# Attention into two expert layers on one core: value products in 16-bit pieces, spread transfers, and a first dense chunk turned by row blocks

### What does this kernel compute?

```python
def attn(q, k, v, n_sink=4, window=128):        # q, k, v: 4 x 8 x 768 x 64
    scores = q @ k.T / sqrt(D)
    keep = is_sink | in_window                   # first 4 keys, or the last 128
    a = softmax(where(keep, scores, -1e9))
    return a @ v

def moe(x, ...):                                 # x: 3072 x 512, 8 experts of 512 x 1024 x 512
    logits = x @ w_gate + modality_bias[modality_id]
    e_idx = argmax(logits)
    gate_w = softmax(logits)[e_idx]
    for e in range(8):                           # every token goes to one expert
        h = relu(x[mask] @ w1[e])
        out[mask] = gate_w[mask] * (h @ w2[e])

def dense(x, w_in, w_out):                       # 512 x 2048 x 512
    h = x @ w_in
    return (h * clip(h + 3, 0, 6) / 6) @ w_out

out = dense(moe(attn(q, k, v)))                  # all float32
```

### Which lines change?

1. The turned probabilities are written as an fp16 high part (ScalarE, all units) and an fp16 rest (VectorE, which subtracts the high part from PSUM). The values are split by GpSimd into three bf16 parts in four dependent steps. Each fp32 value product becomes five 16-bit products. The sinks' turned probabilities go to a tile of their own, in fp32.
2. The sync engine issues the row clearing and the loads of a pair one at a time, each after a given number of scores.
3. TensorE reads one plan word for each expert tile, with the tile's number of halves and the number of experts begun in it; w1_low and w2_low are advanced by J1 beforehand to match. In a tile with one half the first product has 128 columns and not 256.
4. In the first dense chunk each block of 128 rows is transposed when it has been gated, and the first product waits for the split of one chunk of the contraction at a time.

```diff
         v_raw = sf("v_raw", [P, 2, 2, BLOCKS, D])
-        v_one = sf("v_one", [P, 2, 2, BLOCKS, DV])
+        v_one = [sf(f"v_one{q}", [P, 2, 2, BLOCKS, DV], BF16) for q in range(3)]
+        v_rest = sf("v_rest", [P, 2, BLOCKS, D])
         v_band = sf("v_band", [64, PAIRS, SUNK, DV])
...
         p_sink = sf("p_sink", [P, 2, 4, 32])
-        pt = sf("pt", [P, BLOCKS, 4 * P])
+        pt_hi = sf("pt_hi", [P, BLOCKS, 4 * P], FP16)
+        pt_lo = sf("pt_lo", [P, BLOCKS, 4 * P], FP16)
+        sink_t = sf("sink_t", [P, P])
         f.close()
                 for i in range(PAIRS - 2):
-                    for r in range(2 * i, 2 * i + 2):
-                        fill(r)
+                    sp.wait_ge(scores, 2 * BLOCKS * i + 4)
+                    fill(2 * i)
+                    sp.wait_ge(scores, 2 * BLOCKS * i + 6)
                     load_v(i + 2)
+                    sp.wait_ge(scores, 2 * BLOCKS * i + 8)
+                    fill(2 * i + 1)
+                    if 4 <= i < 4 + KC + J1 // 2:
+                        sp.wait_ge(scores, 2 * BLOCKS * i + 10)
+                        load_first(i - 4)
                     if i + 3 < PAIRS:
                         load_pair(i + 3)
-                    if 4 <= i < 4 + KC + J1 // 2:
-                        load_first(i - 4)
                 for r in range(2 * (PAIRS - 2), FILLS):
...
                     pool.wait_ge(pv_done, (i - 1) * BLOCKS)
-                nc.gpsimd.tensor_copy(v_one[:, i % 2, :, :, 0:D], v_raw[:, i % 2]).then_inc(v_ready, 1)
+                parts = [piece[:, i % 2, :, :, 0:D] for piece in v_one]
+                nc.gpsimd.tensor_copy(parts[0], v_raw[:, i % 2]).then_inc(v_step, 1)
+                pool.wait_ge(v_step, 3 * i + 1)
+                nc.gpsimd.tensor_tensor(v_rest[:], v_raw[:, i % 2], parts[0], ALU.subtract).then_inc(v_step, 1)
+                pool.wait_ge(v_step, 3 * i + 2)
+                nc.gpsimd.tensor_copy(parts[1], v_rest[:]).then_inc(v_step, 1)
+                pool.wait_ge(v_step, 3 * i + 3)
+                nc.gpsimd.tensor_tensor(parts[2], v_rest[:], parts[1], ALU.subtract).then_inc(v_ready, 1)
...
-            def copy_turned(t):
+            def columns(u):
+                return 2 * P if u == 0 else 4 * P
+            def high_turned(t):
                 i, u = t // BLOCKS, t % BLOCKS
                 act.wait_ge(turned, t + 1)
-                if i >= 1:
-                    act.wait_ge(pv_done, t - BLOCKS + 1)
-                nc.scalar.copy(pt[:, u, :], pt_bank[t % 2][:]).then_inc(copied_act, 1)
+                if t < UNITS:
+                    if i >= 1:
+                        act.wait_ge(pv_done, t - BLOCKS + 1)
+                    nc.scalar.copy(pt_hi[:, u, 0:columns(u)], pt_bank[t % 2][:, 0:columns(u)]).then_inc(pt_high, 1)
+                if u == 0 and i >= 1:
+                    if i >= 2:
+                        act.wait_ge(pair_summed, i - 1)
+                    nc.scalar.copy(sink_t[:], pt_bank[t % 2][:, 2 * P:3 * P]).then_inc(sink_copied, 1)
             def band_attention():
-                for t in range(UNITS + 1):
+                for t in range(UNITS + 2):
                     if t < UNITS:
                         exp(t)
-                    if t > 0 and (t - 1) % BLOCKS in BY_ACT:
-                        copy_turned(t - 1)
+                    if t > 0:
+                        high_turned(t - 1)
...
-            def copy_first(i):
-                t = i * BLOCKS
-                lo, hi = 0 if i < PAIRS else 2 * P, 3 * P if i > 0 else 2 * P
-                dve.wait_ge(turned, t + 1)
-                if i >= 1:
+            def low_turned_probs(t):
+                u = t % BLOCKS
+                w = 2 * P if u == 0 else 4 * P
+                dve.wait_ge(pt_high, t + 1)
+                if t >= BLOCKS:
                     dve.wait_ge(pv_done, t - BLOCKS + 1)
-                    dve.wait_ge(pair_summed, i - 1)
-                nc.vector.tensor_copy(pt[:, 0, lo:hi], pt_bank[t % 2][:, lo:hi]).then_inc(copied_dve, 1)
-            def copy_third(i):
-                t = i * BLOCKS + 3
-                dve.wait_ge(turned, t + 1)
-                if i >= 1:
-                    dve.wait_ge(pv_done, t - BLOCKS + 1)
-                nc.vector.tensor_copy(pt[:, 3, :], pt_bank[t % 2][:]).then_inc(copied_dve, 1)
+                if u == 0 and t > 0:
+                    dve.wait_ge(sink_copied, t // BLOCKS)
+                nc.vector.tensor_tensor(pt_lo[:, u, 0:w], pt_bank[t % 2][:, 0:w], pt_hi[:, u, 0:w],
+                                        ALU.subtract).then_inc(pt_low, 1)
...
                     i, u = t // BLOCKS, t % BLOCKS
-                    if u == 2:
-                        copy_first(i)
-                    elif u == 4 and i >= 1:
+                    if 2 <= t < UNITS + 2:
+                        low_turned_probs(t - 2)
+                    if u == 4 and i >= 1:
                         normalize(i - 1)
-                    elif u == 5 and t < UNITS:
-                        copy_third(i)
                 dve.wait_ge(pair_out, PAIRS)
             link(nc.vector.tensor_scalar(r_tile[:, 3], iota_k[:], ends[:, NE - 1:NE], None, ALU.is_lt))
-            link(nc.vector.tensor_tensor(plan[:, 5 * ETILES:6 * ETILES], r_tile[:, 0], r_tile[:, 3], ALU.add))
+            link(nc.vector.tensor_tensor(r_tile[:, 0], r_tile[:, 0], r_tile[:, 3], ALU.add))
+            nc.vector.scalar_tensor_tensor(plan[:, 5 * ETILES:6 * ETILES], r_tile[:, 0], float(2 * NE), r_tile[:, 2],
+                                           ALU.mult, ALU.add)
             link(nc.vector.tensor_tensor(cmp, tile_no, of_expert(begins), ALU.is_equal))
...
             dve.sem_inc(h_low_ready, J1)
+            dve.sem_inc(w1_low, J1)
+            dve.sem_inc(w2_low, J1)
             dve.wait_ge(routed, 1)
...
                     last = nc.vector.tensor_scalar(yg[:, r, :], yd[:, r, :], gate[:, bass.ds(m * SUB + r, 1)], None, ALU.mult)
-                last.then_inc(yd_gated, 1)
+                    if isinstance(m, int) and m == 0:
+                        last.then_inc(first_gated, 1)
+                if not (isinstance(m, int) and m == 0):
+                    last.then_inc(yd_gated, 1)
                 n = 0
...
                     for kb in ((0,) if u == 0 else (u - 1, u)):
-                        last = nc.tensor.matmul(dst, pt[:, u, n * P:(n + 1) * P], v_one[:, i % 2, a, kb, :],
-                                                start=u == 0, stop=False, skip_group_check=True)
+                        for step, (p, q) in enumerate(((pt_hi, 0), (pt_hi, 1), (pt_hi, 2), (pt_lo, 0), (pt_lo, 1))):
+                            last = nc.tensor.matmul(dst, p[:, u, n * P:(n + 1) * P], v_one[q][:, i % 2, a, kb, :],
+                                                    start=u == 0 and step == 0, stop=False, skip_group_check=True)
                         n += 1
...
             def sink_values(i):
-                pe.wait_ge(copied_dve, len(BY_DVE) * (i + 1) + 1)
+                pe.wait_ge(sink_copied, i + 1)
                 if i == 0:
...
                     rows = slice(32 * a, 32 * a + SROWS)
-                    last = nc.tensor.matmul(o_bank[a][:, 2 * DV:BLOCKS * DV], pt[rows, 0, 2 * P:3 * P],
+                    last = nc.tensor.matmul(o_bank[a][:, 2 * DV:BLOCKS * DV], sink_t[rows, :],
                                             v_band[rows, i].rearrange("p u d -> p (u d)"),
...
-            def up(k, j, before):
-                pe.wait_ge(w1_low, before * J1 + j + 1)
+            def up(k, j, begun, halves):
+                pe.wait_ge(w1_low, begun * J1 + j + 1)
                 if j == 0:
...
                     for w, x in ((w1_hi, xe_hi), (w1_hi, xe_lo), (w1_lo, xe_hi)):
-                        last = nc.tensor.matmul(bank[j % 2][:, 0:TE], w[:, c, j * P:(j + 1) * P], x[:, c, :],
+                        last = nc.tensor.matmul(bank[j % 2][:, 0:halves * P], w[:, c, j * P:(j + 1) * P], x[:, c, 0:halves * P],
                                                 start=n == 0, stop=n == 3 * KC - 1)
...
             with pe.Fori(0, ETILES) as k:
-                before = plan_at(pe, 2, k, 0, NE - 1)
-                size = plan_at(pe, 5, k, 0, TE // P)
+                word = plan_at(pe, 5, k, 0, 2 * NE * (TE // P) + NE)
+                size = (word >> (2 * NE).bit_length() - 1).with_bounds(min_val=0, max_val=TE // P)
+                begun = (word & (2 * NE - 1)).with_bounds(min_val=0, max_val=NE)
                 for halves in (TE // P, 1):
                     with pe.If(size == halves):
-                        up(k, 0, before)
+                        up(k, 0, begun, halves)
                         for j in range(1, J1):
-                            up(k, j, before)
+                            up(k, j, begun, halves)
                             if j == J1 - 1:
                                 turn_rows(k + 1)
-                            down(k, j - 1, before, halves)
```

(54 more changed lines are left out.)

### Where does the old version spend its time?

The page is one execution under the profiler, slowest core; times in us unless marked ns, Lnnn a source line. Parts: engine busy times, 40 slices in busy tenths (PEclk is TensorE's granted clock), DMA queues, the critical chain, the costliest instruction groups (busy, mean ns, idle before and its releaser), DMA issues.

```text
span 1152.2 us, 17895 instructions
## 1 busy us (share of the span) xinstructions
PE 1092.3 (95%) x6224; PEld 908.2 (79%) x6225; DVE 410.7 (36%) x1032; ACT 377.7 (33%) x742; POOL 139.8 (12%) x167
## 2 busy tenths in 40 slices
PE   6999999939999999999959999999999999999998
PEld 4777777728899889998847887887887887887886
DVE  4645555481222252222435433223223223223222
ACT  4555555611211151112524432222222222222222
POOL 4001000555000030000323231001001000000000
PEclk9999999968999999999979999999999999999999
DMA  8567670526921115111221012002001000001000
GB/s 244 165 216 239 201 232 35 218 94 240 395 77 36 36 55 200 36 36 36 72 65 28 1 37 73 1 1 73 1 1 55 18 0 36 0 0 37 1 1 36
DMA packets 44419, 95.92 MB, mean 83 GB/s; under 512 B 7376, under 2 KB 11472, under 8 KB 43856
## 3 DMA queue, kind: packets, MB, share of 16 engines
q1 hardware_dynamic: 40368, 82.14, 20.9%
q0 software_dynamic: 4000, 13.11, 3.5%
HBM read 54.35 MB, written 40.89 MB: 83 GB/s over the span
## 4 chain that ended last, share of the span: by engine, by line
PE 87%; DVE 3%; POOL 3%; DMA 2%; issue 2%; ACT 2%; SPq 1%; POOLq 1%; DVEq 0%; ACTq 0%
PE banks L1438 22%; PE banks L1424 21%; PE banks L1372 12%; PE banks L1385 11%; PE banks L1237 7%; PE banks L1199 5%; PE banks L1218 5%; POOL x_sorted L608 1%; PE banks L1306 1%; DMA xe<-x_sorted 1%; PE banks L1411 1%; PE banks L1360 1%; PE banks L1248 1%; DVE g_lo L1166 1%; DVE g L1163 1%
## 5 line engine op out<-in xcount | busy, mean ns | idle before, releaser
L1163 DVE SCALAR_TENSOR_TENSOR g<-relu,banks 128x512 f32<-128x512 f32 x96 | 66.1, 688 | 287.5 <-ACT relu L765 287.5
L765 ACT ACTIVATE relu<-banks,three 128x512 f32<-128x512 f32 x96 | 66.2, 690 | 295.3 <-PE banks L1424 295.3
L1438 PE MATMUL banks<-w_out_hi,g_hi 128*128 128x512 f32 x384 | 152.8, 398 | 2.9 <-DVE g_lo L1166 2.9
L1424 PE MATMUL banks<-yt_hi,w_in_hi 128*128 128x512 f32 x384 | 150.1, 391 | 1.5 <-DVE yt_lo L1145 1.5
L1424 PE MATMUL banks<-yt_hi,w_in_lo 128*128 128x512 f32 x384 | 149.9, 390 | 0.0
L1424 PE MATMUL banks<-yt_lo,w_in_hi 128*128 128x512 f32 x384 | 149.9, 390 | 0.0
L1438 PE MATMUL banks<-w_out_lo,g_hi 128*128 128x512 f32 x384 | 149.7, 390 | 0.0
L1438 PE MATMUL banks<-w_out_hi,g_lo 128*128 128x512 f32 x384 | 149.5, 389 | 0.0
L1372 PE MATMUL banks<-xe_hi,w_hi 128*128 128x256 f32 x448 | 128.6, 287 | 4.4 <-DVE xe_lo L1102 2.7
L1372 PE MATMUL banks<-xe_lo,w_hi 128*128 128x256 f32 x448 | 127.7, 285 | 0.0
L1372 PE MATMUL banks<-xe_hi,w_lo 128*128 128x256 f32 x448 | 127.7, 285 | 0.0
(11 more groups left out here) (184 smaller groups left out, 1598.2 us busy)
## 6 DMA issues: line engine op xcount, KB each, us to landing
qk_raw<-in_qk_t SPq DMA_DIRECT2D x16, 778.0 KB, 5.2
w_raw<-in_w SPq DMA_DIRECT2D x24, 512.0 KB, 7.2
x_sorted<-zeros SPq DMA_DIRECT2D x20, 512.0 KB, 7.5
xe<-x_sorted SPq DMA_DIRECT2D x14, 512.0 KB, 4.0
y_sorted<-ye SPq DMA_DIRECT2D x14, 512.0 KB, 3.0
v_raw<-in_v SPq DMA_DIRECT2D x16, 384.0 KB, 9.1
x_plain<-x_all SPq DMA_DIRECT2D x4, 1536.0 KB, 12.9
out_y<-od SPq DMA_DIRECT2D x6, 1024.0 KB, 4.3
```

Source lines behind the costliest of these rows:

```text
L765: nc.scalar.activation(relu3[:, j % 2, :], bank[j % 2][:], ACT.Relu, bias=three[:]).then_inc(f_relu, 1)
L1163: nc.vector.scalar_tensor_tensor(g6[:, j % 2, :], relu3[:, j % 2, :], 6.0, bank[j % 2][:], ALU.min, ALU.mult).then_inc(g6_ready, 1)
L1424: last = nc.tensor.matmul(bank[j % 2][:], w[:, c, j * P:(j + 1) * P], y[:, p, c, :], start=n == 0, stop=n == 3 * KC - 1)
L1438: last = nc.tensor.matmul(bank[4 + r][:], g[:, j % 2, r * P:(r + 1) * P], w[:, j, :], start=j == 0 and n == 0, stop=j == J2 - 1 and n == 2)
```

### How long did it take before?

| | before |
|---|---|
| time, median of 3 | 1156.16 us (1154.22 to 1156.25) |
| profiled execution | 1153.9 us, span 1152.2 us, granted clock 0.978 |
| TensorE busy | 1092.3 us (95%) |
| VectorE busy | 410.7 us (36%) |
| ScalarE busy | 377.7 us (33%) |
| GpSimd busy | 139.8 us (12%) |
| attention, roughly | 10 to 211 us |
| routing and scatter, roughly | 211 to 260 us |
| experts, roughly | 260 to 588 us |
| dense layer, roughly | 588 to 1152 us |

### Did it help?

New time over old: 0.9844, so faster.

The kernel after took 1136.66 us (median; 1135.04 to 1138.01) and the kernel before 1155.19 us (1153.77 to 1156.25): a ratio of 0.9844, 95% interval 0.9831 to 0.9857, or 18.5 us less. The profiled execution took 1136.23 us, its span is 1134.5 us, and the granted clock 0.978 as before.

The account below looks back on a forecast made before the run. The prediction took TensorE to bound attention, at about 12.3 us a pair of heads. Savings of 17 us (attention), 3.5 (first dense chunk) and 3 (experts) were summed as 1156 less 24: 1132 us, range 1118 to 1145.

Parts of the forecast that it names:

- faster: Whole kernel: the outcome that the change shortens the time, given a chance of 0.87.
- same: Whole kernel: the outcome that the time stays as before, given a chance of 0.04.
- attention: Attention stage: 17 us less, counted after not all of the value products' 27 us arrives.
- The value products: Attention on TensorE: 1760 16-bit records at 0.03 us, 53 us in all, 27 us less, 1.7 us a pair.
- The discount for VectorE: Attention: VectorE near 10 us a pair, transposes waiting for copy then subtraction, so 17 us counted of 27.
- The first dense chunk: Start of the dense layer: transposing early blocks beforehand and starting after the first split chunk saves about 3.5 us.
- The experts: Expert tiles: the single plan word and the 128-wide halves of two tiles give an estimated 3 us less.

### Why was the prediction right, and where it was not?

The forecast was 24 us less, 1132 us; 18.5 less and 1136.66 us came, within its range. The change is 1.6%, clear of the spread but under a mark of 2% for "faster"; by that mark it is the "same" to which a chance of 0.04 had been given. The main cause of the outcome is two parts of the change together. Five 16-bit records of 0.030 us in place of two fp32 records of about 0.11 us shorten a pair of heads from 12.42 to 11.14 us, and the spread transfers are what lets TensorE run at that pace. With the transfers put back as before and all else changed, the kernel took 1156.04 us, ratio 1.0014 to the kernel before; with the value products alone, 1159.73 us, longer by 0.5%; with all but the value products, 1151.26 us, a difference of 0.2% whose interval reaches no change. No part alone brings the gain.

**The transfers: left out of the sum, and half of the mechanism.** The prediction named no cost and no gain for them. With the transfers in bursts as before, TensorE stopped in five places of attention for 0.89 to 2.77 us, one of them between two records that share their weights and have no wait between them, and behind three of the stops the clock fell to 0.50 for 3.4 to 10.2 us. Attention ended 16.9 us later, of which the stops are 9.0 and the low clock, by estimate, about the rest. That the bursts cause the stops is shown, since spreading them, with TensorE's program unchanged, removes all of them. That TensorE stood waiting for its program is an inference: in the first 200 us the larger of the two program queues brings 21 packets after, 11 before, as the value records go from 704 to 1760, and each of ten stops, in two runs with the bursts, ended 1.2 to 1.5 us after such a packet had landed. No run delays the packets alone. The Trainium skill (Runtime: NRT & Kernel Launch, Instruction fetch mechanics) says that an engine's instruction memory is refilled in 16 KiB blocks over a transfer queue of its own while it runs, and calls the cost of crossing a block boundary "mostly hidden". The trace agrees on the size (0.02 MB a packet); if the inference holds, that cost was hidden only where the other transfers left room.

**The value products: right in kind, too large.** 1.7 us a pair had been counted from 0.12 us a record before. (704 such records are 84 us and not the 80 that were written; by its own numbers it would have been 2.0.) That was busy time by count; from the timelines, the three batches of a pair take 5.04 us before and 3.61 after, 1.43 less, because a record of before started 0.11 us after the last. The 0.030 us a record of after was right. The Trainium skill (TensorE: Matmul & The Clock Gate, Weight-path perf modes) states that weights of 128 columns in other types than fp32 load faster; the trace agrees, with weight loads of 97 ns after and 192 before.

**The discount for VectorE: wrong, and lucky.** Ten microseconds had been taken off because VectorE would be nearly full and TensorE would wait for copy, then subtraction. With the subtraction cut from 688 to 190 ns a pair went only from 11.14 to about 11.0 us, and with three products in place of five to 9.91, while VectorE was busy for 8.85 us of it. TensorE sets the pace; the longer subtraction costs it some 0.13 us a pair, 2 us in all. That the sum came near for attention (15.8 us less up to the last value product, 17 forecast) is luck: this discount stood in for a gain counted too large, for a first and a last pair that gained less than the others, and for 2.7 us at the start that had not been counted: clearing two more value buffers at 1.40 us each, ahead of the first score.

**The first dense chunk: right.** 3.5 us had been forecast for transposing by blocks of rows; the stretch from the last expert product to the first dense one went from 18.9 to 15.2 us. With the value products alone it stayed at 18.4, and with all but the value products it was 15.8.

**The experts: wrong in sign.** 3 us less had been forecast for the plan word and the 128-wide products. The two tiles with one half did gain 1.28 and 0.84 us, of which the tile behind the first of them gave 0.50 back, but the stretch became 2.8 us longer, since it was 32.21 us from the first result of the first tile to that of the second where it had been 26.72: a pause of 2.68 us with the transfers at about 428 GB/s, and the 0.50 clock around it. With the loads of that moment asked for later and TensorE's program unchanged, the pause was gone. It was gone, too, with the loads as they were and three products in place of five (26.88 us at 410 to 415 GB/s), and it came with the value products alone and the old plan words (32.78 us). So it needs the loads together with the longer value program ahead, and belongs to none of the new plan code; why, stays open. The plan word has no price that can be told apart: a full tile took 23.68 us before, 23.75 after, 23.59 with all but the value products, and 23.74 with the value products alone, which have the old plan words.

What stays open as well: why the clock falls after the wait of about 2 us for the second tile's rows in the kernel after and not after 1.70 us in the kernel before.

### What carries over to other kernels?

When an unrolled engine program gets longer, look at what else the transfer queues carry meanwhile. A stop with no named releaser, in the middle of instructions that wait for nothing, under a full DMA share and with a program packet close by, is the sign; here spreading the bulk transfers over the stage was worth 16.9 us, without which the faster instructions gained nothing. For the pace of a dense stream, take the distance between starts from the timeline, not busy time by count. Test each part of a joint change alone before giving it a share, because here the parts didn't add up.

### What did the runs show of the hardware?

- A 128x128 weight of 16 bits with 65 moving columns costs TensorE 0.030 us at the full clock, two fp32 records of the same product about 0.22 us.
- GpSimd cleared 1560 elements a partition in 1.40 us in fp32 and in 1.40 to 1.42 us in bf16: the narrower type gained nothing.
- The last expert tile, with 128-wide products and one half, ran at full clock in the profiled executions of the kernel after, of that with the loads of the first tile later and of that with the transfers as before. It ran at 0.50, nearly from its first result on, in the three others with such products, and took over 10 us longer (24.4 us with the subtraction cut short, 13.81 in the kernel after). The runs don't show why.
- A named releaser can be a coincidence. At a pair's first value product the trace names GpSimd's value split, which had ended just before; but by the program those products need the split that was made a pair earlier. VectorE's normalizing ended at the same moment (123.38 us, for a first weight load at 123.45), and the program has them wait for that.
